# Sparse attention, expert layer and gated layer in one kernel: products of the last two attention units in other banks, low parts ahead of the last division, and four changes at the ends of stages

**Trace summary.** How to read it: one execution, slowest core, us unless ns; L and a number is a source line. 1 busy time by engine, 2 the same in 40 slices (tenths; PEclk the granted TensorE clock), 3 DMA queues, 4 the chain that set the end, 5 groups by cost and what they waited for, 6 DMA issues and landing times.

```text
span 935.5 us, 16884 instructions
## 1 busy us (share of the span) xinstructions
PE 921.8 (99%) x5639; PEld 807.2 (86%) x5640; DVE 462.5 (49%) x756; ACT 326.6 (35%) x765; POOL 287.8 (31%) x310
## 2 busy tenths in 40 slices
PE   9999988999999999999999999999999999999998
PEld 6888874888888888888799999999999999999997
DVE  5888868855517477573064332333333333333223
ACT  5666662444444444444332122112122122121111
POOL 2333343368668588874200000100010011001000
PEclk9999999999999999999999999999999999999999
DMA  7777772756346266454040000100010001000000
GB/s 162 180 182 177 216 265 82 260 180 213 123 146 224 79 224 214 123 163 163 22 136 1 23 23 1 46 12 11 23 34 11 22 25 43 0 0 23 13 1 34
DMA packets 94070, 90.77 MB, mean 97 GB/s; under 512 B 65712, under 2 KB 66160, under 8 KB 94032
## 3 DMA queue, kind: packets, MB, share of 16 engines
q1 hardware_dynamic: 82480, 63.75, 23.1%
q0 software_dynamic: 7808, 19.96, 6.6%
q10 hardware_dynamic: 3744, 6.58, 1.9%
HBM read 74.24 MB, written 16.02 MB: 96 GB/s over the span
## 4 chain that ended last, share of the span: by engine, by line
PE 96%; DVE 2%; ACT 1%; issue 0%; ACTq 0%; DVEq 0%
PE ps L1624 32%; PE ps L1642 16%; PE ps L1542 15%; PE ps L1523 15%; PE ps L1380 4%; PE ps L1358 3%; PE ps L1368 2%; PE ps L1554 2%; PE ps L1334 2%; PE ps L1496 1%; PE ps L1348 1%; PE ps L1424 1%; PE ps L1436 1%; PE ps L1322 1%; PE ps L1601 1%
## 5 line engine op out<-in xcount | busy, mean ns | idle before, releaser
L1624 PE MATMUL ps<-n_t,arena 128*128 (+1 forms) x1728 | 312.8, 335 | 0.0
L1624 PEld LDWEIGHTS ps<-n_t,arena 128*128 128x128 f32 x1728 | 303.4, 188 | 6.2
L1642 PE MATMUL ps<-arena,u_split 128*128 128x512 f32 x648 | 162.8, 395 | 0.9 <-DVE u_split L1257 0.9
L1542 PE MATMUL ps<-arena,h_t 128*128 x600 | 143.3, 394 | 1.1 <-DVE h_t L1288 1.1
L1523 PE MATMUL ps<-arena,x_t 128*128 x600 | 142.8, 393 | 1.0 <-ACT x_t L824 1.0
L1642 PEld LDWEIGHTS ps<-arena,u_split 128*128 128x128 f32 x648 | 119.6, 188 | 23.5 <-ACT u_split L927 1.3
L1542 PEld LDWEIGHTS ps<-arena,h_t 128*128 128x128 f32 x600 | 110.9, 188 | 24.1 <-issue 1.3
L1523 PEld LDWEIGHTS ps<-arena,x_t 128*128 128x128 f32 x600 | 110.8, 188 | 23.3 <-issue 1.4
L1250 DVE TENSOR_TENSOR act_u<-act_u,ps 128x384 f32<-128x384 f32 x72 | 39.7, 552 | 178.1 <-ACT act_u L916 178.1
L1050 DVE TENSOR_TENSOR arena<-stage,arena 128x2048 fp32r<-128x2048 f32 x39 | 119.4, 3061 | 1.3
L1047 DVE CAST arena<-stage 128x2048 fp32r<-128x2048 f32 x39 | 56.3, 1444 | 101.0 <-PE ps L1542 99.4
(11 more groups left out here) (191 smaller groups left out, 916.8 us busy)
## 6 DMA issues: line engine op xcount, KB each, us to landing
stage<-in_moe_w_dram SPq DMA_DIRECT2D x30, 1024.0 KB, 5.1
y_slots<-y_out ACTq DMA_DIRECT2D x25, 256.5 KB, 2.9
x_g<-x_rows SPq DMA_DIRECT2D x18, 256.0 KB, 6.2
v_local<-in_v_dram SPq DMA_DIRECT2D x24, 128.0 KB, 2.9
stage<-in_moe_w_gate_dram SPq DMA_DIRECT2D x3, 1024.0 KB, 5.1
stage<-in_moe_w_val_dram SPq DMA_DIRECT2D x3, 1024.0 KB, 5.1
stage<-in_moe_w_out_dram SPq DMA_DIRECT2D x3, 1024.0 KB, 5.1
qk_in<-in_q_dram SPq DMA_DIRECT2D x24, 96.0 KB
```

The costliest lines, as they stand in the source:

```text
L1542: last = mm_(ps[:, 6, :], h_t[:, pa, cc, :], arena[:, bass.ds(off + col, 512)], start=cc == 0 and n == 0, stop=cc == KF - 1 and n == 2)
L1624: last = mm_(ps[:, 2 * n + j % 2, 0:MT], arena[:, col:col + P], rows, start=cc == 0 and i == 0, stop=cc == KD - 1 and i == 2)
L1642: last = mm_(ps[:, 4 + t, :], u_split[:, j % 2, pa, t * P:(t + 1) * P], arena[:, at + pb * CH:at + pb * CH + 512], start=j == 0 and i == 0 ...
```

**Starting point.**

| what | value |
|---|---|
| time, median of 3 runs | 934.68 us (934.2 to 934.87) |
| the profiled execution: its time, its span | 937.13 us, 935.5 us |
| granted TensorE clock, mean | 0.998 |
| PE busy | 921.8 us (99%) |
| PE weight loads busy | 807.2 us (86%) |
| DVE busy | 462.5 us (49%) |
| ACT busy | 326.6 us (35%) |
| POOL busy | 287.8 us (31%) |
| share of PE in the chain that ended last | 96% (DVE 2%, ACT 1%) |

**Computes.**

```python
def _attn_ref(q, k, v):                      # (4, 8, 576, 64)
    scores = scale * np.matmul(q, k.transpose(0, 1, 3, 2))
    ...
    mask_local = (rel >= 0) & (rel < 32)                              # heads 0 to 3
    mask_strided = (rel >= 0) & (pos[None, :] % 32 == pos[:, None] % 32)  # heads 4 to 7
    ...
    attn = np.exp(scores)
    attn = attn / (np.sum(attn, axis=-1, keepdims=True) + 1e-09)
    return np.matmul(attn, v)

def _moe_ref(x, w_gate, w_output_gate, w1, w2):   # 8 experts, w1 (8, 512, 1024)
    logits = x @ w_gate
    e_idx = np.argmax(logits, axis=1)
    ...
    for e in range(E):
        h = np.maximum(x[mask] @ w1[e], 0.0)
        ye = h @ w2[e]
        out[mask] = gate_w[mask, None] * eom[mask, e, None] * ye

def _moe2_ref(x, w_gate, w_val, w_out, rms_g):    # w_gate, w_val (512, 1536)
    xn = x / rms * rms_g
    g = xn @ w_gate
    silu = g * (1.0 / (1.0 + np.exp(-g)))
    val = xn @ w_val
    return silu * val @ w_out
```

**Change tried.** In attention, the last two units' products with the values go to banks 2 and 3 in place of 7. The gates are loaded earlier and split after unit 50 in place of unit 53. The last division comes after the low parts of the first two router tiles. The first loads at the start go in another order: each values tile follows one pair of q and k later. For the last expert slot VectorE makes the high part of the first half of h itself. In the last step of the last pass of the gated layer, the passes are the outer loop and the tiles the inner one, and only the third pass waits for the low part of u. The last three tiles of the output are copied and stored by VectorE and the SyncE queue (tiles 0 and 2) and by ScalarE with its own queue (tile 1).

```diff
--- before.py
+++ after.py
@@ -331,7 +331,10 @@
         list_stored = sem("list_stored")
         list_loaded = sem("list_loaded")
         scale_sq_ready = sem("scale_sq_ready")
+        h_last_high = sem("h_last_high")
         h_last_low = sem("h_last_low")
+        last_copied = sem("last_copied")
+        second_stored = sem("second_stored")
         last_stored = sem("last_stored")
         first_mean_ready = sem("first_mean_ready")
         mean_ready = sem("mean_ready")
@@ -369,6 +372,11 @@
             return ap.rearrange("o h (i c) d -> c i (o h) d", c=CLASSES)[i]
 
 
+        def value_bank(n):
+
+            return {NU - 2: 2, NU - 1: 3}.get(n, 7) if isinstance(n, int) else 7
+
+
         FIRST_BANK = [2, 3, 1]
 
         XG_BANK = [0, 1, 4, 5]
@@ -450,7 +458,9 @@
 
                     sp.wait_ge(v_zero, 1)
                 load_qk(ONE(0), w, w, wait=False)
-                load_v(ONE(0), w, w, wait=False)
+                if w:
+                    load_v(ONE(0), w - 1, w - 1, wait=False)
+            load_v(ONE(0), QKB - 1, QKB - 1, wait=False)
             for w in range(QKB, QK_AHEAD + 1):
                 load_qk(ONE(0), w, w)
             with sp.Fori(0, B - 1) as b:
@@ -468,7 +478,7 @@
                 loads(lambda o: ONE(B - 1), (B - 1) * UNITS + j, j, qk=j + QK_AHEAD < UNITS)
                 if 2 <= j < 6:
                     early_half(*divmod(j - 2, 2))
-                if j == 6:
+                if j == 1:
                     for n, src in enumerate((w_gate, w_eom)):
                         sp.dma_start(gates[:, :, n * E:(n + 1) * E], src.rearrange("(c p) e -> p c e", p=P))\
                           .then_inc(gates_in, 16)
@@ -498,12 +508,12 @@
                 chunk(2 + n % 2, src.rearrange("(c p) n -> p c n", p=P), before=E * EC + (n - 3 if n < 2 else n - 1))
 
 
-            for t in range(MTT):
+            for t in range(0, MTT, 2):
                 row = pinned(out[(ST + t) * P:(ST + t + 1) * P, :])
 
-                sp.wait_ge(o_copied, ST + t + 1)
+                sp.wait_ge(o_copied, ST + t // 2 + 1)
                 sp.dma_start(row, o_buf[t][:, :]).then_inc(last_stored, 16)
-            sp.wait_ge(last_stored, 16 * MTT)
+            sp.wait_ge(last_stored, 32)
 
         @block.gpsimd
         def _(pool):
@@ -837,12 +847,13 @@
                 if not (isinstance(s, int) and s == 0):
 
                     act.wait_ge(h_low, 2 * s)
-                for half in range(2):
+                last = isinstance(s, int) and s == SLOTS - 1
+                for half in range(1 if last else 0, 2):
                     rows = slice(half * 4, half * 4 + 4)
                     act.wait_ge(h_tr_ready, 2 * s + half + 1)
                     src = ps[:, 4 + half, :].rearrange("p (c t) -> p c t", c=4)
                     high = act.activation(h_t[:, 0, rows, :], src, ACT.Copy)
-                    if isinstance(s, int) and s == SLOTS - 1:
+                    if last:
                         high.then_inc(h_copied, 1)
                     else:
                         act.activation(h_raw_t[:, rows, :], src, ACT.Copy).then_inc(h_copied, 1)
@@ -945,6 +956,12 @@
                 with act.Fori(0, 2) as ring:
                     pass_steps(pair * 2 + ring + 1, next_ring=ring * (-1) + 1)
             pass_steps(NM - 1)
+            act.wait_ge(out_ready, NM * MTT - 1)
+            act.wait_ge(o_stored[1], 16 * (NM - 1))
+            act.activation(o_buf[1][:, :], ps[:, 5, :], ACT.Copy).then_inc(last_copied, 1)
+            act.wait_ge(last_copied, 1)
+            act.dma_start(out[(ST + 1) * P:(ST + 2) * P, :], o_buf[1][:, :]).then_inc(second_stored, 16)
+            act.wait_ge(second_stored, 16)
 
         @block.vector
         def _(dve):
@@ -993,7 +1010,7 @@
                 _, _, nq, _, _ = unit(j)
                 r = j % 2
                 dve.wait_ge(attn_ready, n + 1)
-                heads = ps[0:nq, 7, 0:HL * DV].rearrange("p (h d) -> p h d", h=HL)
+                heads = ps[0:nq, value_bank(n), 0:HL * DV].rearrange("p (h d) -> p h d", h=HL)
                 dve.tensor_scalar(sums[0:nq, r, :].unsqueeze(2), heads[:, :, DH:DV], 1e-9, None,
                                   ALU.add).then_inc(sum_ready, 1)
                 dve.wait_ge(sum_ready, n + 1)
@@ -1031,14 +1048,13 @@
             for n in range((B - 1) * UNITS + XO + 1, NU):
                 attn_step(n, n % UNITS, b_off=B - 1, more=n + 2 < NU)
 
-                if n == NU - 3:
+                if n == NU - 6:
 
                     dve.wait_ge(gates_in, 48)
                     dve.tensor_copy(gates_split[:, :, 0, :], gates[:, :, :]).then_inc(gates_ready, 1)
                     dve.wait_ge(gates_ready, 1)
                     dve.tensor_tensor(gates_split[:, :, 1, :], gates[:, :, :], gates_split[:, :, 0, :].bitcast(FP32),
                                       ALU.subtract).then_inc(gates_ready, 1)
-            normalise(B - 1, UNITS - 1, NU - 1)
 
 
             def split(n, place, loads, high, low):
@@ -1059,6 +1075,8 @@
 
             for k in range(NT):
                 copy_low_x(k)
+                if k == 1:
+                    normalise(B - 1, UNITS - 1, NU - 1)
 
 
             steps = [0]
@@ -1258,7 +1276,7 @@
                                   ALU.subtract).then_inc(u_low, 1)
 
             def copy_out(mm, first=False):
-                for t in range(MTT):
+                for t in range(0, MTT, 2 if isinstance(mm, int) and mm == NM - 1 else 1):
                     dve.wait_ge(out_ready, mm * MTT + t + 1)
                     if not first:
 
@@ -1284,7 +1302,16 @@
 
             def last_h_low_part(half):
                 rows = slice(half * 4, half * 4 + 4)
-                dve.wait_ge(h_copied, 2 * (SLOTS - 1) + half + 1)
+                if half:
+                    dve.wait_ge(h_copied, 2 * (SLOTS - 1) + 1)
+                else:
+
+                    dve.wait_ge(slots_done, SLOTS)
+                    dve.wait_ge(h_low, 2 * (SLOTS - 1))
+                    dve.wait_ge(h_tr_ready, 2 * (SLOTS - 1) + 1)
+                    dve.tensor_copy(h_t[:, 0, rows, :], ps[:, 4, :].rearrange("p (c t) -> p c t", c=4))\
+                       .then_inc(h_last_high, 1)
+                    dve.wait_ge(h_last_high, 1)
                 dve.tensor_tensor(h_t[:, 1, rows, :], ps[:, 4 + half, :].rearrange("p (c t) -> p c t", c=4),
                                   h_t[:, 0, rows, :].bitcast(FP32), ALU.subtract).then_inc(h_last_low, 1)
 
@@ -1374,10 +1401,14 @@
                 pe.wait_ge(v_loaded[j], b_off * 16 + 16)
                 pe.wait_ge(probsT_copied, n + 1)
 
-                pe.wait_ge(attn_copied, n)
+                if value_bank(n) == 7:
+                    pe.wait_ge(attn_copied, n)
+                else:
+
+                    pe.wait_ge(probs_ready, NU - 1)
                 for ch in range(HL):
                     head = ch % 2 * 2 + ch // 2
-                    last = mm_(ps[0:nq, 7, head * DV:(head + 1) * DV], probs_t[:, j % 2, ch, 0:nq],
+                    last = mm_(ps[0:nq, value_bank(n), head * DV:(head + 1) * DV], probs_t[:, j % 2, ch, 0:nq],
                                v_rows(j)[:, head, :], start=True, stop=True)
                 last.then_inc(attn_ready, 1)
 
@@ -1460,10 +1491,10 @@
             for g in range(NM):
                 for k in range((g + 1) * MTT, min((g + 2) * MTT, NT)):
                     transpose_x(k)
+                if g < 2:
+
+                    pe.wait_ge(attn_copied, NU - 1 + g)
                 logits(g)
-                if g == 1:
-
-                    pe.wait_ge(attn_copied, NU)
                 if g:
                     transpose_logits(g - 1)
             transpose_logits(NM - 1)
@@ -1632,11 +1663,21 @@
                 if first:
                     pe.wait_ge(chunks_ready, E * EC + ORDER["out", g] + 1)
                 pe.wait_ge(u_high, kk + 1)
+                at = PLACE["out", g] * BLOCK + c4 * 512
+                if isinstance(mm, int) and mm == NM - 1 and j == FC - 1:
+                    for i, (pa, pb) in enumerate(PASSES):
+                        if i == 2:
+                            pe.wait_ge(u_low, kk + 1)
+                        for t in range(MTT):
+                            last = mm_(ps[:, 4 + t, :], u_split[:, j % 2, pa, t * P:(t + 1) * P],
+                                       arena[:, at + pb * CH:at + pb * CH + 512], start=False, stop=i == 2)
+                            if i == 2:
+                                last.then_inc(out_ready, 1)
+                    return
                 pe.wait_ge(u_low, kk + 1)
                 if j == 0 and not first:
 
                     pe.wait_ge(o_copied, mm * MTT)
-                at = PLACE["out", g] * BLOCK + c4 * 512
                 for t in range(MTT):
                     for i, (pa, pb) in enumerate(PASSES):
                         last = mm_(ps[:, 4 + t, :], u_split[:, j % 2, pa, t * P:(t + 1) * P],
```

**Forecast.** The prediction took TensorE, busy for 99% of the span, to bound the kernel, so only its pauses or the tail could be won: 1.7 - 0.3 + 1.1 + 0.4 = 2.9 us, from 934.7 to 931.8 us, between 930.8 and 933.3.

**After the run.** Change in run time: -0.27%.

| what | before | after |
|---|---|---|
| time, median | 934.85 us (934.12 to 936.85, 10 runs) | 932.84 us (931.83 to 933.05, 10 runs) |
| ratio of after to before | | 0.9973 (95% interval 0.9964 to 0.9982) |
| the profiled execution: its time, its span | 937.13 us, 935.5 us | 933.05 us, 931.4 us |
| granted TensorE clock, mean of that execution | 0.998 | 1.0 |
| PE busy | 921.8 us | 919.7 us |

The change makes the kernel 0.27% faster, 2.0 us by the medians. The two profiled spans lie 4.1 us apart, twice that: of 44 later executions of the kernel before, 18 show a mean granted clock of 0.998 and 936.6 to 937.6 us, 26 show 1.0 and 934.1 to 935.6 us, and the profiled execution of before belongs to the first sort.

A forecast was written before the change was run, and what follows sets the result against it.

The forecast's parts named there:

- The tail: End of the kernel: first six products stop waiting for u's low part (0.56 us), last copy queues behind tile 0's; 0.4 us counted.
- The pauses at the end of attention: Between attention and router: TensorE's pauses of 0.57 and 1.16 us both go, 1.7 us gained, less 0.3 us for the gates' split.
- The banks: Second-last attention unit: banks of their own remove TensorE's 0.57 us pause before its products with the values, held by the division.
- The order of the low parts: Router's fifth transpose: low parts ahead of the last division remove TensorE's 1.16 us wait for the first low part.
- Splitting the gates earlier: End of attention: the split falls where VectorE has hardly any idle time; costs it about 0.4 us, TensorE perhaps 0.3 us.
- The last slot: Last expert slot: idle VectorE makes both parts of h, about 0.65 us each, so TensorE's 1.09 us wait goes; 1.1 us gained.
- The reordered first loads: Start of the kernel: the new order of loads removes no wait of TensorE; 0 us.
- The gates' split as the way to a slower kernel: Attention and router: split stalls every remaining unit, first router groups wait for delayed low parts; ends at 935.2 us, no chance given.

**Why the forecast held in its direction and range, and where its sum went wrong.**

The forecast was 931.8 us (930.8 to 933.3), 2.9 us less than 934.7 us; the change brought 932.84 us, 2.0 us less. **The main cause of the gain is that TensorE, which is busy for 99% of the span, lost two sets of pauses: those between attention and the router, worth 1.49 us, and the one at the last expert slot, worth 1.04 us.** Each was shown by putting it back. With only the end of attention as before, the stretch from the last scores to the router's first products took 9.47 us in place of 7.98 us, and the kernel 933.88 us. With the high part of the last slot's first half on ScalarE again, and the first loads in the old order, the stretch at the last slot took 2.56 us in place of 1.52 us, and the kernel 933.88 us as well. Behind them the router took 33.5 us and the gated layer 456.2 us in every trace, whatever had been saved ahead of them, as the forecast had it. Only the expert layer varied, from 301.45 to 302.05 us.

**The tail: the step that failed.** The forecast counted 0.4 us for the last nine products starting earlier and the last copy ending earlier. Both happened: the products lost their wait for the low part of u (0.91 us of pause became 0.23 us), and the last copy ended 0.5 us sooner against that low part. But the span ended 0.14 us later against it: from the last copy to the end it took 3.10 us in place of 2.46 us. The forecast had taken that stretch as fixed. It is not: the three last stores, 0.79 MB together, move at about 400 GB/s and so take 2.1 us in one unbroken block. That block began 1.5 us after the first copy started, with the old tail as with the new one, and with the passes outside and the tiles inside the first tile is finished as late as nearly all products. With the old order of products, copies and stores put back, the pause of 0.91 us returned and the stretch from the low part to the end fell from 6.34 to 6.23 us. With one of the three stores left out, and every copy in its place, it fell to 5.84 us. In the old order the stores are issued 0.7 us apart, at the pace of the copies, and each lands 2.0 us after its issue; in the new one they are issued within 0.6 us, and the slowest takes 2.7 us. Which part of the loss is due to the order of the products and which to the split of the copies wasn't separated. The Trainium skill, page "DMA: Bandwidth & Descriptors", section "Where 436 GB/s comes from", states a ceiling of 435 GB/s for the 16 ports together, and about 358 GB/s as what binds transfers between HBM and SBUF. The measurement decides: the full slices of the changed kernel's block stand at 369 to 437 GB/s, above the second figure and close to the first. The block was no shorter for a second engine issuing one of the stores: 2.1 us with two engines as with one.

**The pauses at the end of attention: right in their net, wrong in their parts.** The forecast was 1.7 us less 0.3 us, net 1.4 us; measured 1.49 us. The banks were put at the 0.57 us of their pause and were worth 0.94 us: with all products in bank 7 again, the second-last unit's eight products start 1.71 us behind the eight before them, with banks of their own 0.79 us. The order of the low parts was put at its pause of 1.16 us and was worth 0.75 us, since the division that was moved in between the low parts holds the third one, and TensorE now pauses 0.70 us ahead of the router's first products. That new pause is what the forecast did not see: it checked the first consumer behind the moved division and not the second. Splitting the gates earlier was put at up to 0.3 us and cost 0.11 us (the products behind the last scores start 0.93 us after them in place of 0.82 us). These three make 1.58 us, 0.09 us more than all of them put back together.

**The last slot: right.** Forecast 1.1 us, measured 1.04 us, with VectorE at 0.69 us for each part in place of the 0.65 us that was reckoned.

**The reordered first loads: nothing to see,** as forecast. The first 7.5 us of an execution vary by over 1 us between traces of either order, as its first twelve products take 4.32 to 5.30 us; behind them both orders take 111.5 us to the last scores. So a gain or loss behind the first products is excluded to 0.1 us, and one within them stays open.

**The gates' split as the way to a slower kernel** did not come about: VectorE's 0.4 us delayed TensorE's products once by 0.1 us, and no later unit stalled for it. The low parts behind the moved division cost the pause of 0.70 us and no more, so they did not eat the gain either.

**The clock, which the forecast did not see.** The profiled execution of the kernel before had the granted clock at 0.50 to 0.58 for about 3.5 us, right behind two pauses of 0.56 and 0.57 us that stood 1.7 us apart; 0.50 is the lower of the two levels, 1.2 in place of 2.4 GHz. The Trainium skill, page "TensorE: Matmul & The Clock Gate", section "What's actually happening", states that a gate passes only a part of the pulses of a 2.4 GHz clock, depending on how busy TensorE was; the trace agrees, with eight products at 1.19 us in place of 0.70 us and twelve transposes at 2.57 us in place of 1.48 us. The drop cost 1.54 us in that stretch and came in 18 of 44 executions of the kernel before, in 4 of 22 of the two kernels that had the products in bank 7 again (1 of 12 and 3 of 10), and in none of 41 executions of the five kernels with banks of their own for the last two units. So the change takes the drop away as well. That it does so by taking away the second of the two pauses fits these counts, but only one execution with a drop has a trace; in the others it is read from a mean clock lower by 0.002. Why it comes in some executions and not in others was not settled, nor why it was rarer with the end of attention put back than in the kernel before, nor what makes up the rest of the 2.4 us between the medians of before's two groups (937.06 and 934.66 us), of which the drop is 1.54 us.

**The sum.** 1.49 + 1.04 - 0.14 = 2.4 us without the drop. Without it the kernel before takes 934.1 to 935.6 us (median of 26 such executions 934.66 us), which is 1.8 us above 932.84 us. The 0.6 us between the two is less than what the start varies (1.3 us) and as much as what the expert layer varies (0.6 us), and both are part of every time. That the end of attention came out within 0.1 us of its forecast is in part luck: it was put 0.4 us too low at the banks and 0.4 us too high at the order of the low parts, and the two errors cancelled. The tail, put 0.5 us too high, was the one that nothing made up for. The 4.1 us between the two profiled spans are 1.54 us of drop, 1.49 us at the end of attention, 1.04 us at the last slot and 0.3 us in the expert layer, less 0.14 us at the tail and 0.18 us at the start.

**What to carry to other kernels.**

At the end of a kernel count two ends, that of the last copy and that of the flow of all the last stores, which starts with the first copy: an order that finishes all tiles together can win the first and lose the second. When work is moved into a queue, check each later item of that queue against its own consumer; a pause of 1.16 us that was taken away came back as one of 0.70 us at the next one. Before a profile is taken as the kernel's usual one, compare its time with the median and its granted clock with 1.0: the trace of 937.13 us held 1.5 us that 26 of 44 executions don't have.

**What was unexpected of the hardware.**

- Two pauses of TensorE of under 0.6 us each, 1.7 us apart, in a stretch where it had otherwise been busy, were followed by 3.5 us at a granted clock of 0.50 to 0.58 in some executions of one and the same program; with only one of these pauses the mean clock showed no such drop in 41 executions.
- A store of 256 KB landed 2.0 to 2.1 us after its issue when the three followed each other at 0.7 us, and after up to 2.7 us when they were issued within 0.6 us, at a joint flow of about 400 GB/s.
- The first twelve bf16 products of an execution (128x512) took 4.32 to 5.30 us, and seven of the same kind 10 us later 1.68 us. With the transposes behind them they moved the start of everything that follows by up to 1.3 us from execution to execution.
